# Attention and two gated feed-forward layers: the split of each phase's second weight unit is moved into the phase before

## The edit

The splits of the second unit of each phase (hi_a, hi_s and hi_4 on ScalarE, lo_a, lo_s and lo_4 on VectorE) leave the first unit of that phase. They are now done in the phase before: after the split of the sixth piece of w_out (c == 3), or after that of the last piece of w2 (f == 5). Those of the very first phase are done before its first unit. The first unit of a phase splits no unit's weights any more, and all others split the next one's as before. No work is added or taken away.

```diff
--- before.py
+++ after.py
@@ -816,16 +816,13 @@
                 nc.scalar.activation(hh[:, gv % GUNITS, :, :], cb[:, :, :], ACT.Copy).then_inc(h_hi, 1)
 
             def unit(n):
-                more = n + 1 < UNITS * SUPERS
                 before = not first_of_phase(n)
-                if more and before:
+                more = before and n + 1 < UNITS * SUPERS
+                if more:
                     hi_a(act, n + 1)
                     hi_s(act, n + 1)
                 copy_of(n, "a", s1b, 1, c11_ok, s1_ok)
                 copy_of(n, "b", s5b, 5, c22_ok, s5_ok)
-                if more and not before:
-                    hi_a(act, n + 1)
-                    hi_s(act, n + 1)
                 if before:
                     c21(n - 1)
                 if more:
@@ -836,7 +833,15 @@
                 if before:
                     rest(n - 1)
 
+            def second_hi(n):
+
+                if n < UNITS * SUPERS:
+                    hi_a(act, n)
+                    hi_s(act, n)
+                    hi_4(act, n)
+
             act.wait_ge(o_ok, HEADS)
+            second_hi(1)
             for s in range(SUPERS):
                 n0, c0 = UNITS * s, PIECES * s
                 for j in range(2 * GUNITS):
@@ -850,6 +855,8 @@
                 for c in range(OUTS):
                     if c + 2 < OUTS:
                         split_piece(c0 + c + 2)
+                    if c == 3:
+                        second_hi(n0 + 2 * GUNITS + 1)
                     if c % 3 == 2:
                         d = c // 3
                         for a in range(2):
@@ -877,6 +884,8 @@
                     for f in range(EF):
                         if f + 2 < EF:
                             split_piece(c0 + OUTS + EF * e + f + 2)
+                        if f == 5:
+                            second_hi(n0 + 2 * GUNITS + UUNITS * (e + 1) + 1)
                         if e == E - 1 and s + 1 < SUPERS:
                             if f == 1:
                                 act.wait_ge(xb_in, 16 * (s + 2))
@@ -992,6 +1001,13 @@
                 nc.vector.tensor_tensor(pr[:, e::E], dp[:, :, e], dinv[:, :], ALU.mult).then_inc(dp_step, 1)
             dve.wait_ge(dp_step, 3 + E)
 
+            def second_lo(n):
+                if n < UNITS * SUPERS:
+                    lo_a(dve, n)
+                    lo_s(dve, n)
+                    lo_4(dve, n)
+
+            second_lo(1)
             for s in range(SUPERS):
                 n0, c0 = UNITS * s, PIECES * s
                 for j in range(2 * GUNITS):
@@ -1005,6 +1021,8 @@
                 for c in range(OUTS):
                     if c + 2 < OUTS:
                         split_piece(c0 + c + 2)
+                    if c == 3:
+                        second_lo(n0 + 2 * GUNITS + 1)
                     if c % 3 == 2:
                         d = c // 3
                         if d < 2:
@@ -1026,6 +1044,8 @@
                     for f in range(EF):
                         if f + 2 < EF:
                             split_piece(c0 + OUTS + EF * e + f + 2)
+                        if f == 5:
+                            second_lo(n0 + 2 * GUNITS + UUNITS * (e + 1) + 1)
                         if e == E - 1 and s + 1 < SUPERS:
                             if f == 1:
                                 dve.wait_ge(xb_in, 16 * (s + 2))
```

## The computation

```python
# attention: q, k, v are (4, 8, 576, 64) float32, block-causal mask with blocks of 64
scores = np.matmul(q, k.transpose(0, 1, 3, 2)) / np.sqrt(D)
scores = np.where(mask, scores, -1000000000.0)
attn = np.exp(scores - np.max(scores, axis=-1, keepdims=True))
attn = attn / (np.sum(attn, axis=-1, keepdims=True) + 1e-09)
x = np.matmul(attn, v)                     # then reshaped to (2304, 512)
# gated layer: w_gate, w_val are (512, 1536), w_out is (1536, 512)
gate = 1.0 / (1.0 + np.exp(-(x @ w_gate)))
x = gate * (x @ w_val) @ w_out
# four experts: w1 is (4, 512, 1024), w2 is (4, 1024, 512)
p = domain_probs / (domain_probs.sum(-1, keepdims=True) + 1e-09)
for e in range(4):
    out += p[:, e:e + 1] * (np.maximum(x @ w1[e], 0.0) @ w2[e])
```

## Baseline

| what | value |
|---|---|
| time, median of 3 runs | 1495.35 us (1494.45 to 1496.03) |
| profiled execution, its own time | 1492.58 us |
| its span in the profile | 1490.8 us |
| TensorE matmuls (PE) busy | 1421.8 us, 95% |
| TensorE weight loads (PEld) busy | 1287.8 us, 86% |
| VectorE (DVE) busy | 906.5 us, 61% |
| ScalarE (ACT) busy | 724.9 us, 49% |
| GpSimd (POOL) busy | 422.9 us, 28% |
| mean granted TensorE clock | 0.989 of full speed |

### One profiled run, no edit

The page is one execution under the profiler, slowest core; times in us unless marked ns, Lnnn a source line. Parts: engine busy times, 40 slices in busy tenths (PEclk is TensorE's granted clock), DMA queues, the critical chain, the costliest instruction groups (busy, mean ns, idle before and its releaser), DMA issues.

```text
span 1490.8 us, 22232 instructions
## 1 busy us (share of the span) xinstructions
PE 1421.8 (95%) x7816; PEld 1287.8 (86%) x7816; DVE 906.5 (61%) x1561; ACT 724.9 (49%) x1472; POOL 422.9 (28%) x665
## 2 busy tenths in 40 slices
PE   5999989599999999999999999999999999999999
PEld 4777777499998889888999989888889999888897
DVE  4888878677546447376773637364767637364463
ACT  4888867466444334253662524242546536253341
POOL 3555555244202213031440203031134303021110
PEclk9999999699999999999999999999999999999999
DMA  7878796122204122132222222131222312031212
GB/s 172 187 172 209 183 240 153 39 80 86 85 29 142 43 71 77 38 100 83 65 79 85 85 72 78 36 109 41 78 85 71 99 43 85 31 111 43 71 36 78
DMA packets 200958, 136.76 MB, mean 92 GB/s; under 512 B 65904, under 2 KB 170384, under 8 KB 200848
## 3 DMA queue, kind: packets, MB, share of 16 engines
q1 hardware_dynamic: 200784, 135.31, 32.5%
q0 software_dynamic: 64, 0.04, 0.1%
HBM read 97.55 MB, written 9.44 MB: 72 GB/s over the span
## 4 chain that ended last, share of the span: by engine, by line
PE 67%; DVE 4%; POOL 3%; ACT 3%; issue 2%; DMA 1%; SPq 0%; ACTq 0%; POOLq 0%; DVEq 0%
PE pb L1056 23%; PE pb L1058 22%; PE pb L1057 22%; DVE ul L608 2%; ACT uh L588 1%; DMA craw<-in_moe_w_dram 1%; POOL us L688 1%; POOL us L683 1%; POOL us L686 1%; POOL us L684 1%; ACT uh L581 1%; ACT s1b L786 1%; DVE xcl L542 0%; DVE hl L942 0%; ACT hh L816 0%
## 5 line engine op out<-in xcount | busy, mean ns | idle before, releaser
L1056 PE MATMUL pb<-xch,ul 128*128 128x384 f32 x1176 | 401.0, 341 | 24.0 <-ACT s1b L786 14.9
L1058 PE MATMUL pb<-xch,uh 128*128 128x384 f32 x1176 | 394.4, 335 | 0.0
L1057 PE MATMUL pb<-xcl,uh 128*128 128x384 f32 x1176 | 394.1, 335 | 0.0
L683 POOL TENSOR_TENSOR us<-ura 128x256 f32<-128x256 f32 x84 | 62.4, 743 | 882.7 <-DVE ul L608 880.1
L1056 PEld LDWEIGHTS pb<-xch,ul 128*128 128x128 f32 x1176 | 221.1, 188 | 47.3 <-issue 21.2
L1058 PE MATMUL pb<-ch,rh 128*128 128x512 f32 x576 | 224.7, 390 | 0.0
L1057 PE MATMUL pb<-cl,rh 128*128 128x512 f32 x576 | 224.5, 390 | 0.0
L1056 PE MATMUL pb<-ch,rl 128*128 128x512 f32 x576 | 224.1, 389 | 0.0
L1057 PEld LDWEIGHTS pb<-xcl,uh 128*128 128x128 f32 x1176 | 221.4, 188 | 0.4
L1058 PEld LDWEIGHTS pb<-xch,uh 128*128 128x128 f32 x1176 | 221.2, 188 | 0.0
L894 DVE TENSOR_TENSOR cl<-craw,ch 128x512 fp32r<-128x512 f32 x132 | 88.8, 687 | 122.2 <-ACT ch L780 122.1
(11 more groups left out here) (101 smaller groups left out, 2615.1 us busy)
## 6 DMA issues: line engine op xcount, KB each, us to landing
ura<-in_moe_w_dram SPq DMA_DIRECT2D x96, 256.0 KB, 3.0
craw<-in_moe_w_dram SPq DMA_DIRECT2D x96, 256.0 KB, 2.7
ura<-in_moe_w_gate_dram SPq DMA_DIRECT2D x36, 256.0 KB, 3.3
ura<-in_moe_w_val_dram SPq DMA_DIRECT2D x36, 256.0 KB, 3.2
craw<-in_moe_w_out_dram SPq DMA_DIRECT2D x36, 256.0 KB, 3.1
qhl<-qth SPq DMA_DIRECT2D x32, 144.0 KB, 2.7
qhl<-qtl SPq DMA_DIRECT2D x32, 144.0 KB, 2.6
qlh<-qtl SPq DMA_DIRECT2D x32, 144.0 KB, 2.6
```

The costliest lines, as they stand in the source:

```text
L683: nc.gpsimd.tensor_tensor(us[:, 0, :], a21, a22, ALU.add).then_inc(us_ok, 1)
L1056: nc.tensor.matmul(acc, lhs[1], rhs[0], start=start, stop=False, skip_group_check=True)
L1057: nc.tensor.matmul(acc, lhs[0], rhs[1], start=False, stop=False, skip_group_check=True)
L1058: return nc.tensor.matmul(acc, lhs[0], rhs[0], start=False, stop=stop, skip_group_check=True)
```

## Forecast, written ahead of the run

From 280 us on TensorE was taken to bound the kernel, by its matmul stream and the gaps in it; 19.6 - 0.8 = 18.8 us off, some 1 us given back, gave 1477.5 us, range 1474.0 to 1484.5 us.

## On the chip

The kernel now needs 1.4% less time.

The changed kernel takes 1474.92 us (median of 4 runs, 1473.19 to 1476.21), the kernel before beside it 1494.9 us: a ratio of 0.9864, with a 95% interval of 0.9851 to 0.9878. On another chip it was 1477.58 us (4 runs) against 1495.5 us (9 runs), 0.9878 (0.9862 to 0.9894). So 18 to 20 us went, 1.2 to 1.4%; the spans of the two profiled executions, 1490.8 and 1472.6 us, differ by 18.2 us. The mean granted TensorE clock was 0.989 before and 0.99 after, so the clock isn't what changed.

The account below looks back on a forecast made before the run.

Parts of the forecast that it names:

- the wait for s1b is lost in full: TensorE's weight loads wait for ScalarE's s1b copy 15 times, once a phase, 19.6 us; all 1.3 us of each is lost.
- the late sums in a single buffer cause it: Each phase's start: GpSimd, sharing one sum buffer, ends the third unit's sums late, so s1b comes and TensorE goes on 1.27 us late.
- 1.3 us would be to spare: After the change s1b is ready near 509.9, where TensorE asks at 511.2; the wait goes with 1.3 us to spare.
- in the very first phase 0.8 of 1.3 us stays: First phase only: the third unit's load is itself late, GpSimd has 3.3 us of sums, some 0.8 us of wait stays.
- the moved copies would not hold up the pieces of w_out and w2: Moved copies go where ScalarE and VectorE have room; if they delay pieces, 25 us lost against 19 gained, 1502 us; slower: 0.03.
- the waits for the copy u2b, in other units, stay: The waits for u2b, 5.1 us, belong to other units and are unchanged.
- some 1 us comes back at other waits: Of the 18.8 us taken off, some 1 us is given back at other waits.
- the sum, 19.6 - 0.8 - 1 us: Whole kernel: 19.6 us of s1b waits, less 0.8 us that stays in the first phase, less some 1 us given back.

## Afterwards

### Why the prediction was right

The forecast was 1477.5 us, within 1474.0 to 1484.5 us; measured were 1474.9 us, and 1477.6 us on another chip, against 1494.9 and 1495.5 us of the kernel before.

The main cause of the gain is that GpSimd can now sum the third unit's weight blocks before the phase begins, since the one buffer for these sums is set free a phase earlier. Before, these sums came late, ScalarE's split of them came late behind them, and behind that split the copy s1b, for which TensorE waits. TensorE's weight loads waited for s1b 15 times, once in each phase, 19.6 us in all; now they wait once, 1.7 us. The difference, 17.9 us, is nearly all of the 18.2 us between the two profiled spans.

- That the wait for s1b is lost in full, since nothing refills the gap: right. A stall of 1.3 us per phase went, and an expert phase went from 63.51 to 62.26 us.
- That the late sums in a single buffer cause it: right, and shown twice. With only the split of the second unit's sums moved, 2.3 of the 3.9 us of moved work, the kernel took 1475.5 us; with only the rest moved, 1488.6 us; before, 1496.1 us on that chip. With nothing moved and a second sum buffer, used at the third unit of each phase alone, it took 1475.4 us, against 1477.6 us of the changed kernel and 1495.5 us of before on the same chip.
- A simpler account, which the prediction didn't give, is that only ScalarE's order in the second unit is at fault. It fell: with nothing moved and the copies s1b and s5b put first in that unit the kernel took 1494.0 us, against 1496.1 us of before. The delay of the sums came out one unit later, as waits for s1b and for c22, the sum that VectorE makes of product 7 and s5b.
- That 1.3 us would be to spare: right. Needless ScalarE work that made s1b 0.96 us later left the expert phase at 62.26 us, 2.07 us later made it 63.09 us; the room is 1.24 us.
- That in the very first phase 0.8 of 1.3 us stays because its third unit's weights land late: the cause was right, but the 0.5 us that this would have gained didn't come. The wait there is 1.7 us, more than the 1.3 us of before, but 0.9 us in the changed kernel on the other chip. In both the phase gained nothing, 144.6 and 144.4 us, against 144.4 before. In the three traces s1b was there 5.2 us (before), 5.0 and 4.9 us after ScalarE had that load, so the load sets the time of s1b there, and the length of the wait only tells how early TensorE asks. With that load issued earlier no wait for s1b was left and the phase took 143.2 us; with the next group's tokens loaded later as well, 142.5 us.
- That the moved copies would not hold up the pieces of w_out and w2: right. TensorE has no waits for them in the profile after, and the rest of an expert phase, from its fourth unit to the next phase, is 41.46 us in both kernels.
- That the waits for the copy u2b, in other units, stay: right, 5.1 us before and after.
- That some 1 us comes back at other waits: the matmuls' waits for c22 went from 3.0 to 4.0 us, but that this is an effect of the change isn't shown. They were 4.7 us in the changed kernel on the other chip, and 1.9 us with the next group's tokens loaded later. Where that load stood ahead of two pieces of w2, they took 8.6 to 9.5 us to land, before as well as after.

So the sum, 19.6 - 0.8 - 1 us, held both in its mechanism and in its main term. That the second median, 1477.6 us, meets the forecast to 0.1 us is luck: the medians of the two chips are 2.7 us apart.

### What to carry to other kernels

Where several engines hand a single buffer round, find the step that sets it free, and ask when its next filling could start at the earliest; moving that one step (here two instructions, ScalarE's and VectorE's split of the sums) was worth as much as moving all the work around it. Putting the copy that is waited for ahead of the late work gained 2 us of 20 here, since the late buffer is handed on from unit to unit: follow the chain into the next unit before reckoning a gain. And a second buffer takes away an order as well as a wait: here it let GpSimd run beside VectorE on the chain that TensorE waits for. That ate three quarters of the gain until it was ruled out (1490.8 us against 1475.4 us).

### What the runs showed of the hardware

VectorE's subtraction of two SBUF tiles and GpSimd's sums take longer when they overlap: 128x1024 took 1.75 instead of 1.22 us, 128x512 took 1.23 instead of 0.68 us, and a 128x256 sum on GpSimd 1.72 instead of 0.74 us. The same is seen in the changed kernel, where a 128x1536 subtraction of VectorE, 2.08 us long, starts at 331.17 and GpSimd's 128x256 sum, started at 331.72, took 2.13 us. The Trainium skill, page "SBUF — State Buffer", section "SBUF: two separate sides", has VectorE and GpSimd share one pair of ports as an exclusive lock, held for a whole instruction, when VectorE has two SBUF inputs and GpSimd reads SBUF. The longer times of both engines agree with it. In the kernel with two buffers GpSimd's sum of 1.72 us ended at 347.52, 0.60 us after VectorE's subtraction of 1.75 us; alone it takes 0.74 us, so most of its longer time fits a wait for VectorE's end. The records overlap, so they don't show by themselves which of the two was held.

Two 256 KB loads just behind a 1536 KB load of tokens on the same queue landed 8.6 to 9.5 us after their issue; with that load moved away they took 3.8 to 4.3 us.
